# Attention before two MLPs: one 128-row matmul per sink product, minima as biases, values a pair behind, unrolled code

## The edit

- The sink product of a block is one 128-row matmul where it was three 8-row ones. The row space holds three copies of the sink probabilities and sink values (`TERMS`), scaled per row by 1, -1 or 0 (`pick`, from `cases`) to be high or low parts; the sink values of all pairs are loaded once (`v_snk`), split (`v_sp`) and spread into `v_ex`, with zero rows elsewhere.
- The row maximum and its scaling become one row minimum of the negated, scaled scores, which is the bias itself.
- Values run a whole pair behind the scores, one block per step; the sink probabilities are transposed in the next pair, into the bank of the transposed probabilities.
- The low parts of the probabilities are taken one step later on VectorE (`LO_LAG`); sum and reciprocal are separated.
- No loops: attention and second MLP are written out. Two weight tiles instead of six are split during attention, the others in the first block of the first MLP.

```diff
-            def sink_values(u, par, j):
-                if j == 0:
-                    pe.wait_ge(sk_hi, u + 1)
-                    pe.wait_ge(sk_lo, u + 1)
-                if j % 2 == 1:
-                    pe.wait_ge(sk_half, 2 * u + (j // 2 + 1))
+            def sink_values(u, j):
                 c0 = (j + 2) * P
-                rows = slice(j * STEP_ROWS, j * STEP_ROWS + 2 * SINK)
-                last = three(O_bank[c0 // N][:, c0 % N:c0 % N + P], v_sp[par][rows, HI, :], v_sp[par][rows, LO, :],
-                             psk[rows, HI, :], psk[rows, LO, :], False, True, skip=True)
...
+                return pe.matmul(O_bank[c0 // N][:, c0 % N:c0 % N + P], v_ex[:, j, u, :], psk[:, :],
+                                 start=False, stop=True, skip_group_check=True)
...
+            def transpose_sinks(u, bk):
+                pe.wait_ge(p_sink, (NQ - 2) * (u + 1))
+                pe.transpose(bk[:, 0:P], p_snk[:, u % 2, :, :], ident[:, :]).then_inc(sk_done, 1)
...
+            def values(u, kb):
...
+                if kb == NQ - 2:
+                    if u == 0:
+                        pe.wait_ge(vx_loaded, 16 * (NQ - 2))
+                    pe.wait_ge(sk_lo, u + 1)
+                    for j in range(2):
+                        last = sink_values(u, j)
+                    last.then_inc(o_ready, 1)
...
+            for u in range(UNITS):
                 for n in range(NQ):
...
+                    scores(u, n)
+                    if u == 0 and n == 0:
+                        transpose_qk(0, 1)
                     if n == QK_AT[2]:
                         transpose_qk(u, 2)
+                    if gs >= T_LAG:
+                        transpose_probs(*divmod(gs - T_LAG, NQ))
+                    if n in QK_AT[0:2] and u + 1 < UNITS:
+                        transpose_qk(u + 1, QK_AT.index(n))
+                    if u:
+                        values(u - 1, n)
...
+            sc.preload_act_table_set("natural_log_exp_and_others")
+            act.wait_ge(snk_zeros, 1)
+            for j in range(2, NQ - 2):
+                load_sinks(act, j)
+            qk_high(0, 0)
...
-                        ve.tensor_tensor_reduce(probs[:, r, h, lo_col:], S_bank[(2 * n + h) % 3][:, lo_col:ROW],
-                                                mask[:, :], 1.0, -3.0e38, ALU.add, ALU.max,
-                                                st[:, MX, r, h:h + 1]).then_inc(s_taken, 1)
-                    dve.wait_ge(s_taken, 2 * kk + 2)
-                    ve.tensor_scalar(st[:, NB, r, :], st[:, MX, r, :], -SCALE, None, ALU.mult).then_inc(nb_ready, 1)
+                    ve.tensor_tensor_reduce(probs[:, r, h, lo_col:], S_bank[(2 * n + h) % 3][:, lo_col:ROW],
+                                            mask_of(n)[:, :], -SCALE, 3.0e38, ALU.add, ALU.min,
+                                            st[:, NB, r, h:h + 1]).then_inc(s_taken, 1)
...
+            def sinks_low(u, bk):
+                dve.wait_ge(sk_hi, u + 1)
+                ve.scalar_tensor_tensor(out=psk[:, :], in0=bk[:, 0:P], scalar=pick[:, P_LO:P_LO + 1],
+                                        in1=psk[:, :].bitcast(F32), op0=ALU.mult, op1=ALU.add).then_inc(sk_lo, 1)
...
+            for u in range(UNITS):
                 for n in range(NQ):
...
+                    row_minima(u, n)
+                    if gs:
+                        sum_of(*divmod(gs - 1, NQ))
+                    if gs >= LO_LAG:
+                        probs_low(*divmod(gs - LO_LAG, NQ))
+                    if gs:
+                        scale_of(*divmod(gs - 1, NQ))
...
-            if m == 0 and t == 0 and 3 <= f < FT - EARLY + 3:
-                return [EARLY + f - 3]
+            if m == 0 and t == 0 and f + W_AHEAD < FT:
+                return [f + W_AHEAD]
```

More of the change, by code:

```diff
@@ L59, in attention_and_two_mlps @@
     v_h = v.rearrange("b h (n p) d -> (b h) p n d", p=P)
-    v_sinks = [v.rearrange("b h s d -> s (b h) d")[0:SINK, h::2, :] for h in range(2)]
+    v_sinks = v.rearrange("b h s d -> s (b h) d")[0:SINK]
     w_up = [w.rearrange("(k p) (f m) -> f p k m", p=P, m=P) for w in (w_in, w_in2)]
@@ L147, in attention_and_two_mlps @@
         qk_lo = sem("qk_lo")
+        qk_sink_hi = sem("qk_sink_hi")
         qk_sink = sem("qk_sink")
@@ L169, in attention_and_two_mlps @@
         pv_done = sem("pv_done")
+        o_ready = sem("o_ready")
+        cases_zero = sem("cases_zero")
+        cases_set = sem("cases_set")
+        cases_cut = sem("cases_cut")
+        pick_ready = sem("pick_ready")
+        vs_hi = sem("vs_hi")
+        vs_ready = sem("vs_ready")
+        vx_zeros = sem("vx_zeros")
+        vx_loaded = sem("vx_loaded")
         x_hi = sem("x_hi")
@@ L195, in attention_and_two_mlps, with slot_of, load_sinks, mask_of @@
         CONSTS = 14
-        X_PARTS = ((0, N, PVS - 1), (N, S, PVS))
-        X_LAST_PARTS = ((0, 256, 2), (256, N, PVS - 1), (N, S, PVS))
+        X_PARTS = ((0, N), (N, S))
+        X_LAST_PARTS = ((0, 256), (256, N), (N, S))
         X_FIRST = 2 * UNITS - 1
         X_ALL = 2 * UNITS + 1
[L202 to L223, removed]
+        def slot_of(g):
+            return g % RING
+        def load_sinks(eng, j):
+            for i in range(2 * TERMS):
+                row = j * STEP_ROWS + i * SINK
+                eng.dma_start(v_snk[row:row + SINK, :, :, :].rearrange("p u h d -> p (u h) d"), v_sinks).then_inc(v_snk_loaded, 16)
+        def mask_of(n):
+            return (m_first, m_one, m_far)[min(n, 2)]
         def each_step(eng, step):
@@ L235, in each_step @@
                     step(m, tn, f, (t + 1) * FT + f)
[L236 to L242, removed]
+            for t in range(TB):
+                for f in range(2 if t == 0 else 0, FT):
+                    step(1, t, f, STEPS + t * FT + f)
         def weight_jobs(m, t, f):
-            if m == 0 and t == 0 and 3 <= f < FT - EARLY + 3:
-                return [EARLY + f - 3]
+            if m == 0 and t == 0 and f + W_AHEAD < FT:
+                return [f + W_AHEAD]
             if m == 0 and t == TB - 1 and f >= 3:
                 return [FT + f - 3]
-            if m == 1 and isinstance(t, int) and t == 0 and f == 0:
+            if m == 1 and t == 0 and f == 0:
                 return [2 * FT - 3]
-            if m == 1 and isinstance(t, int) and t == 0 and f == 1:
+            if m == 1 and t == 0 and f == 1:
                 return [2 * FT - 2, 2 * FT - 1]
@@ L285, in _, with reload_qk @@
             sp.dma_start(co[:, 4:6], b.rearrange("(o n) -> o n", o=1).to_broadcast([P, 2])).then_inc(co_loaded, 16)
+            def reload_qk(u, c):
+                if u < UNITS:
+                    sp.wait_ge(tq_done, 3 * (u - 1) + c + 1)
+                    load_qk(u, c)
+            reload_qk(1, 0)
+            reload_qk(1, 1)
             sp.wait_ge(snk_zeros, 1)
[L287 to L290, removed]
+            for j in range(2):
+                load_sinks(sp, j)
@@ L291, in _ @@
+            reload_qk(1, 2)
             load_w(0, 0, 0)
             load_w(0, 1, 1)
[L294 to L303, removed]
+            sp.wait_ge(vs_ready, 1)
+            sp.wait_ge(vx_zeros, 1)
+            for j in range(NQ - 2):
+                rows = slice(j * STEP_ROWS, (j + 1) * STEP_ROWS)
+                sp.dma_start(v_ex[rows, j, :, :].bitcast(F32), v_sp[rows, :, :, :].rearrange("p u h d -> p u (h d)").bitcast(F32)).then_inc(vx_loaded, 16)
@@ L304, in unit @@
+            for u in range(UNITS - 1):
                 sp.wait_ge(v_hi, u + 1)
                 sp.wait_ge(v_lo, u + 1)
-                sp.sem_inc(sp_passed, 1)
                 load_v(u + 1)
[L308 to L313, removed]
-            reload_qk(1, 0)
-            reload_qk(1, 1)
-            unit(0, 0, True, True)
@@ L318, in _ @@
[L318 to L323, removed]
+                reload_qk(u + 2, 0)
+                reload_qk(u + 2, 1)
+                reload_qk(u + 2, 2)
+            for job in range(2, 2 * FT):
                 sp.wait_ge(w_lo, job - 1)
@@ L328, in store @@
                 for i in range(4):
-                    sp.wait_ge(y_taken, t * 4 + (4 * TB + i + 1))
-                    sp.dma_start(out_rows[i // 2, bass.ds(t * 256 + (i % 2) * P, P), :],
+                    sp.wait_ge(y_taken, 4 * TB + 4 * t + i + 1)
+                    sp.dma_start(out_rows[i // 2, t * 256 + (i % 2) * P:t * 256 + (i % 2) * P + P, :],
                                  (h2 if i % 2 == 0 else den)[:, :]).then_inc(out_stored[i % 2], 16)
-            with sp.Fori(0, TB - 1) as t:
+            for t in range(TB - 1):
                 store(t)
@@ L386, in w_low @@
                     op.then_inc(w_lo, 1)
-            def unit(u, uh, par, first, last):
-                for n in range(NQ):
[L390 to L411, removed]
-                        g.tensor_tensor(v_pad[par][:, LO, NQ // 2:, 0:4:3, :], v_nat[:, NQ // 2:, :, :],
```

(195 more changed lines are left out.)

293 lines of the change are left out of this document (122 added, 171 removed).

## The computation

```python
keep = is_sink | in_window            # 4 sinks; 0 <= row - col < 128
scores = np.where(keep, scale * q @ k.T, -1e9)
a = np.exp(scores - scores.max(-1, keepdims=True))
a = a / (a.sum(-1, keepdims=True) + 1e-9)
x = (a @ v)                           # rearranged to 1536 x 512
h = x @ w_in
g = (a0 + a1*h + a2*h**2 + a3*h**3) / (1 + abs(b0)*abs(h) + abs(b1)*h**2 + 1e-6)
y = g @ w_out
h = y @ w_in2
out = (h / (1 + np.exp(-1.702 * h))) @ w_out2
```

## Baseline

| | us |
|---|---|
| median of 3 executions (lowest to highest) | 691.57 (691.38 to 692.3) |
| the profiled execution's own time | 692.46 |
| its span in the profile | 690.6 |
| busy: TensorE, VectorE, ScalarE, GpSimd | 670.7, 423.6, 370.2, 156.0 |
| busy of the 40 us from 60 us on (attention), in that order | 37.3, 35.6, 31.5, 26.4 |
| busy of the 40 us from 180 us on (first MLP, weight tiles split beside it) | 40.0, 34.7, 33.6, 18.9 |

### Its profile

One profiled execution on the slowest core, in us unless ns is written; L12 is line 12 of the kernel. 1 busy time (PEld: TensorE's weight loads), 2 busy tenths in 40 slices (PEclk: granted clock), 3 DMA queues, 4 the chain that ended last, 5 costly groups with the idle time before them and its releaser, 6 DMA issues.

```text
span 690.6 us, 10542 instructions
## 1 busy us (share of the span) xinstructions
PE 670.7 (97%) x3304; PEld 548.1 (79%) x3304; DVE 423.6 (61%) x904; ACT 370.2 (54%) x738; POOL 156.0 (23%) x239
## 2 busy tenths in 40 slices
PE   4999999999999999999999999999999999999998
PEld 3787878888888878888878888888888888888886
DVE  4788888877888899888898885222222222232222
ACT  4687878766888677666788887111112211111112
POOL 5466666620444000000034444100000000000000
PEclk9999999999999999999999999999999999999999
DMA  5433434200222000000012223000001000010001
GB/s 144 106 96 95 105 97 104 54 1 1 93 92 93 30 1 1 0 2 0 1 61 93 92 91 92 1 0 1 0 18 44 0 0 0 0 62 0 1 1 61
DMA packets 62501, 29.91 MB, mean 43 GB/s; under 512 B 40448, under 2 KB 56832, under 8 KB 62464
## 3 DMA queue, kind: packets, MB, share of 16 engines
q1 hardware_dynamic: 62464, 29.44, 15.0%
HBM read 26.28 MB, written 3.15 MB: 43 GB/s over the span
## 4 chain that ended last, share of the span: by engine, by line
PE 85%; DVE 7%; issue 3%; SPq 2%; ACT 1%; DMA 1%; DVEq 0%; POOL 0%; POOLq 0%
PE bank L433 29%; PE bank L435 27%; PE bank L434 27%; DVE probs L823 2%; PE bank L446 1%; SPq L269 1%; DVE qk_t L772 1%; DVE PT L787 1%; PE bank L476 1%; PE bank L477 1%; DVE st L798 1%; DVE X L912 1%; DMA k_nat<-in_k_dram 1%; DVE st L827 0%; SPq L290 0%
## 5 line engine op out<-in xcount | busy, mean ns | idle before, releaser
L433 PE MATMUL bank<-X,W 128*128 128x512 f32 (+1 forms) x384 | 151.7, 395 | 0.0
L435 PE MATMUL bank<-X,W 128*128 128x512 f32 (+1 forms) x384 | 151.3, 394 | 0.0
L434 PE MATMUL bank<-X,W 128*128 128x512 f32 (+1 forms) x384 | 150.6, 392 | 0.0
L886 DVE TENSOR_TENSOR bank<-vm,bank 128x512 f32<-128x512 f32 x48 | 33.4, 696 | 185.8 <-ACT vm L724 185.8
L724 ACT ACTIVATE vm<-bank 128x512 f32<-128x512 f32 x48 | 28.9, 601 | 202.7 <-PE bank L435 202.7
L384 POOL TENSOR_TENSOR W<-stage,W 128x512 fp32r<-128x512 f32 (+1 forms) x64 | 81.9, 1295 | 223.0 <-ACT W L626 222.4
L435 PEld LDWEIGHTS bank<-X,W 128*128 128x128 f32 x384 | 72.5, 189 | 16.7
L434 PEld LDWEIGHTS bank<-X,W 128*128 128x128 f32 x384 | 72.5, 189 | 16.7
L433 PEld LDWEIGHTS bank<-X,W 128*128 128x128 f32 x384 | 72.4, 188 | 16.0
L433 PE MATMUL bank<-G,W 128*128 128x512 f32 x192 | 75.9, 395 | 1.1 <-DVE G L850 1.1
L433 PE MATMUL bank<-W,G 128*128 128x512 f32 x192 | 75.9, 396 | 0.0
(11 more groups left out here) (102 smaller groups left out, 1252.0 us busy)
## 6 DMA issues: line engine op xcount, KB each, us to landing
stage<-in_moe_w_in_dram SPq DMA_DIRECT2D x32, 256.0 KB, 2.7
stage<-in_moe_w_out_dram SPq DMA_DIRECT2D x32, 256.0 KB, 3.0
q_nat<-in_q_dram SPq DMA_DIRECT2D x48, 64.0 KB, 2.1
k_nat<-in_k_dram SPq DMA_DIRECT2D x48, 64.0 KB, 2.1
v_nat<-in_v_dram SPq DMA_DIRECT2D x16, 192.0 KB, 2.7
out_dram<-h SPq DMA_DIRECT2D x5, 256.0 KB, 2.0
out_dram<-den SPq DMA_DIRECT2D x5, 256.0 KB, 2.1
out_dram<-lg SPq DMA_DIRECT2D x1, 256.0 KB, 2.1
```

Source lines behind the costliest of these rows:

```text
L433: pe.matmul(o, wh, mh, start=start, stop=False, skip_group_check=skip)
L434: pe.matmul(o, wh, ml, start=False, stop=False, skip_group_check=skip)
L435: return pe.matmul(o, wl, mh, start=False, stop=stop, skip_group_check=skip)
L886: ve.tensor_tensor(gate_bank[f % 2][:, :], vm[:, f % 2, :], h_bank[f % 2][:, :], ALU.mult).then_inc(g_ready, 1)
```

## Timing with the edit

Run time went up by 1.3%.

The changed kernel takes 700.82 us (median of 4, 699.29 to 701.21) against 691.81 us: 1.0126 times the time before, 95% interval 1.0108 to 1.0143, 9.0 us slower. The prediction was 679 us. The profiled execution took 700.66 us, with a span of 698.5 us.

The account below looks back on a forecast made before the run. Attention was taken as bound by a chain of waits alternating between TensorE and VectorE, with no single engine setting the pace, and MLP arithmetic as unchanged. Sum: 691.6 - 13.5 + 1 = 679 us, range 670 to 688.

Parts of the forecast that it names:

- the 13 us that should have been gained: Attention stage: 1.7 us saved a pair, counted as 13.5 us over eight pairs.
- both savings: Attention chain: 1.5 us a pair off TensorE's sink matmuls, 2.4 us off VectorE's scaling of maxima; not adding up in full.
- 1.7 us a pair: Attention: net saving counted for each head pair, 13.5 us over eight, from 17.2 us a pair before.
- the exponentials start one VectorE instruction earlier: Attention: the exponentials were to start one instruction earlier, named as a further gain without a size of its own.
- 1.5 + 2.4 - 1.3: Attention, us a pair: TensorE's shorter sink products, VectorE's missing scaling of the maxima, less the new wait in block 4.
- the spacing of 0.11 us a matmul: TensorE in attention: four single 128-row sink matmuls at the present spacing were to take about 0.4 us.
- The wait for the sinks: Attention, block 4: TensorE's values wait for VectorE's minima, low part and sink part of the same step, some 1.3 us.
- The sink products: TensorE in attention: four sink products, 1.9 us a pair, become four single matmuls of about 0.4 us, saving 1.5 us.
- The weight tiles: First MLP block: the moved tiles find room at one a step, TensorE full, ScalarE 33.6 and VectorE 34.7 of 40 us.
- the 1 us for a late start: Kernel start: about 1 us lost because ScalarE issues twelve sink loads before its first copy.
- The strongest way to slower: Block 4's knot round VectorE, TensorE, ScalarE, VectorE idles both main engines some 3 us a pair: 697 us; slower, chance 0.10.

## Review

### Why the prediction was wrong

**The main cause.** The change also moved ScalarE's two exponentials of a step ahead of its copies of the transposed probabilities, of q and k, and of x, which the list of changes does not name. With the first two kinds of copies put ahead again, 7.8 of the 9.0 us came back. VectorE needs the copy of q and k (later of x) before it can go on to the next row minima, and ScalarE needs the minima before it can go on to the next exponentials. Within each step each of the two engines waits for the other: VectorE waited 30.5 us for the q and k copies and 13.8 us for the x copies (before 6.0 us and none), ScalarE 39.1 us for the minima (before 10.7 us).

TensorE's pauses in the changed kernel, of up to 2.0 us, are followed by stretches at the lower of its two clock levels, 1.2 instead of 2.4 GHz; the granted clock was 0.92, 0.91 and 0.83 in the three windows of attention, where it had been 1.00. The ring leaves such pauses by itself: with the sink products and their waits left out, the clock was no higher (0.92, 0.86 and 0.84).

Three runs show the parts. With the copies of the probabilities and of q and k put ahead of the exponentials again and all else as changed, the kernel took 693.0 us instead of 700.8. With the order as changed, and filler matmuls in TensorE's pauses that hold the clock at 1.00, it took 692.1 us, with VectorE's waits nearly unchanged (44.0 us, and 44.3 without the filler). With the copies first, and the first sink products and the first copy of x one step later, it took 675.0 us. So holding the clock gives back 8.7 of the measured 9.0 us, even with the filler's own time in it, and the 13 us that should have been gained (17 in the last of these runs) went into the ring of ScalarE and VectorE and, once that is open, into the wait for the sink parts and the copies of x. These amounts overlap and must not be added: the order alone gives back 7.8 us, the filler alone 8.7 us, and either brings the kernel just to the time before.

**The step that failed** is that both savings, TensorE's shorter sink products and VectorE's missing scalings, lie on a chain that alternates between these two engines and shorten it by 1.7 us a pair. A pair grew from 16.9 to 18.2 us instead. The savings were real, but the chain was taken from the kernel before as if the order of work on each engine stayed. In the changed kernel it runs over ScalarE, which held 1% of the chain before and 9% after. The prediction counted it as a gain that the exponentials start one VectorE instruction earlier, and did not look at the copies that now stand behind them on ScalarE. That order alone, put into the kernel before, made it 64 us slower (755.6 us): an instruction that goes ahead on an engine sets back what stands behind it there, and whoever waits for that. The 1.7 us is less than the terms that were named give (1.5 + 2.4 - 1.3 = 2.6 us); the prediction does not say how it was cut.

The Trainium skill, page "TensorE: Matmul & The Clock Gate", section "Architectural detail: the array is 16× 32×32, not 1× 128×128", says that ScalarE and VectorE take their queues strictly in order. The trace agrees: the chain after goes from the exponentials (1.10 us) straight into the two copies (0.48 and 0.49 us).

**The clock was left out of the sum.** The prediction reckoned TensorE's work at the spacing of 0.11 us a matmul. After the waits in the trace of the changed kernel (0.49 us before 37.67 us, 0.80 us before 39.10 us, 1.20 us before 44.41 us) the spacing rises to 0.21 us until about 48.3 us, and this comes again in every pair. From 18 to 180 us the four windows of the changed kernel add up to 35 us at half clock (twice the sum of length times the missing share).

The same page of the Trainium skill, section "A second HAM failure mode: psum-queue depth-cycling", tells of a kernel in which short, frequent pauses between groups of matmuls make the clock swing and cost throughput. The trace agrees: from the second pair on no wait of TensorE for another engine in attention is longer than 2.04 us, and the clock falls in every pair. The section "HAM oscillation — how this bites in real kernels" of the same page of the Trainium skill charges half of the time at the lower clock; by that the 35 us would cost an estimated 17 us. Holding the clock with filler gave back 8.7 us, with filler matmuls on 6.3 us of the chain between 42.89 and 128.23 us; so the price may be more than 8.7 us, and whether it is 17 us stays open.

**The wait for the sinks** ahead of the values of block 4 was seen, and put at 1.3 us a pair. TensorE waited 0.80 us there in six pairs of the changed kernel and 1.09 us in the seventh. Its price was misjudged both ways: with the sink products left out the kernel fell by only 2.4 us, while after the order was put back the wait grew to 11.1 us in seven pairs, up to 2.0 us each, with low clock behind the three longest, and taking it away was worth 13 us with the sinks left out. With the sinks kept and taken one step later, and the first copy of x with them, it was 18 us. A wait that is hidden by another has no price of its own.

**What was right.** The sink products: 0.31 us for two, where one of three matmuls had taken 0.47 us. The weight tiles: TensorE is full at 40.0 of 40 us beside them, and from the first MLP matmul to the end it is 543.3 us (before 544.4). The size of the gain that the attention can give: with the copies first and the sink products and x copies later the kernel ends at 675.0 us, and 679 was forecast. **What else was wrong:** the 1 us for a late start. The first scores come 0.8 us later (8.32 us, before 7.52), but none of that is left at the second pair, which starts 0.8 us earlier than before. The strongest way to slower was named with the wrong ring, over the sinks, and its 697 us came near the measured time by chance.

**What stays open** is how the 18 us between the kernel with the order put back (693.0 us) and the one with the sink products and x copies a step later as well (675.0 us) divide into the wait for the sinks, the copies of x and the clock behind them: holding the clock in that kernel was not tried, nor moving the x copies alone. Another change of order stayed in every run of the changed kernel: ScalarE copies q and k in the step of their transposes, where before two of three copies came a step later. With the other copies first, VectorE still waited 15.2 us for the q and k copies (before 6.0 us). The ring does not need this, since the kernel before closes it without, but what it adds was not tested. The unrolling was not tested alone; with it in place the kernel reached 675.0 us.

### What to carry to other kernels

When a change reorders instructions, write down the order on every engine for one step and follow each wait round: two engines that work in order and each wait for the other's product of the same step form a ring, whatever their busy shares say. Put the copies that another engine is waiting for ahead of the work that has slack, and take a result one step after the step that makes it. Where a stage keeps TensorE only just busy, cost its pauses twice: once as time, and once as the clock that is lost after them; filler matmuls in the pauses are a cheap test that helps to tell the two apart, as long as the time that the filler takes itself is counted.

### What the runs showed of the hardware

- Adding sixteen matmuls a pair that nothing reads made the kernel 8.7 us faster (700.8 to 692.1 us), by holding the granted clock at 1.00 where it had been 0.83 to 0.92.
- The lower level came after pauses of at most 2.04 us on TensorE (changed kernel, from the second pair on). The length of one pause did not tell whether it came: a wait of 1.81 us in the kernel with the copies first was followed by full clock, one of 0.80 us in the changed kernel (at 91 us, 1.4 us behind one of 0.49 us) by half clock. In one pair of the kernel with the copies first, a single wait of 1.95 us was followed by 9 us at half clock (from about 71 to 80 us), and that pair took 18.9 us where the next two took 16.3 and 15.2.
- In the kernel before, moving the exponentials ahead of the copies cost 64 us, with the clock at 0.71 in the window from 60 us on, although it runs the same 10542 instructions.
